# ScalarE lays a front step's mixing bias behind the copy of the fourth transform instead of ahead of the negative part

### Which function is being tuned?

```python
X = np.fft.rfft(x, axis=1)
Yr = Xr @ w_r - Xi @ w_i + b_r
Yi = Xr @ w_i + Xi @ w_r + b_i
Yr = np.sign(Yr) * np.maximum(np.abs(Yr) - lam, 0.0)
Yi = np.sign(Yi) * np.maximum(np.abs(Yi) - lam, 0.0)
y = np.fft.irfft(Y, n=x.shape[1], axis=1)
...
h = x @ w_in
P = a[0] + a[1] * h + a[2] * h2 + a[3] * h3
Q = 1.0 + np.abs(b[0]) * np.abs(h) + np.abs(b[1]) * h2
g = P / (Q + 1e-06)
return (g @ w_out).astype(np.float32)
```

### Which lines change?

In the front's loop of ScalarE, the call that lays the bias of step u moves from behind the copy of the second transform to behind the copy of the fourth transform of block u-2. Its waits and its work stay as they are, and the loop behind the front is not touched.

```diff
             for u in range(PRE + 2):
                 if u < PRE:
                     evacuate_s2(u, h_ps[0][:, u % 2, :])
-                    lay_bias(u, h_ps[1][:, u % 2, :])
                 if 1 <= u <= PRE:
                     below(u - 1, h_ps[1][:, (u - 1) % 2, :])
                 if u >= 2:
                     evacuate_s4(u - 2, (d0, d1)[u % 2][:, :])
+                if u < PRE:
+                    lay_bias(u, h_ps[1][:, u % 2, :])
                 if u in EARLY_S1:
                     g = EARLY_S1[u]
                     evacuate_s1(g, o_ps[:, g % 2, :])
```

### What did one profiled run look like?

One profiled execution on the slowest core, in us unless ns is written; L12 is line 12 of the kernel. 1 busy time (PEld: TensorE's weight loads), 2 busy tenths in 40 slices (PEclk: granted clock), 3 DMA queues, 4 the chain that ended last, 5 costly groups with the idle time before them and its releaser, 6 DMA issues.

```text
span 1406.0 us, 21581 instructions
## 1 busy us (share of the span) xinstructions
PE 1366.8 (97%) x7406; PEld 963.7 (69%) x7406; DVE 1308.3 (93%) x1630; ACT 1209.7 (86%) x1750; POOL 632.6 (45%) x417
## 2 busy tenths in 40 slices
PE   7988999999999999999999999999999999999997
PEld 3865677677777776777777776776766666666666
DVE  5676999999999989999999999999999999999998
ACT  4687998988988989888888988888888889898985
POOL 0001544444444444444445545545545555555554
PEclk9999999999999999999999999999999999999999
DMA  8986666666457656656555656555555545555453
GB/s 275 283 245 141 150 159 140 139 145 152 105 125 160 151 111 142 131 119 132 118 125 116 129 111 131 124 115 110 117 113 111 117 90 118 116 111 115 86 100 72
DMA packets 97850, 188.07 MB, mean 134 GB/s; under 512 B 11152, under 2 KB 57680, under 8 KB 97744
## 3 DMA queue, kind: packets, MB, share of 16 engines
q0 software_dynamic: 29952, 98.58, 38.3%
q1 hardware_dynamic: 67792, 88.12, 21.3%
HBM read 50.60 MB, written 37.49 MB: 63 GB/s over the span
## 4 chain that ended last, share of the span: by engine, by line
PE 75%; DVE 12%; DMA 4%; issue 3%; POOL 2%; ACT 2%; SPq 0%; ACTq 0%; POOLq 0%
PE h_ps L569 28%; PE o_ps L599 10%; PE o_ps L584 10%; PE o_ps L586 10%; PE d L484 6%; DVE den L1118 3%; PE d L546 3%; DVE num L1124 3%; DVE g_hi L1113 3%; PE d L502 2%; POOL g_lo L1203 2%; DVE num L1138 2%; DMA spec<-s_out 2%; PE d L477 2%; PE d L471 2%
## 5 line engine op out<-in xcount | busy, mean ns | idle before, releaser
L1203 POOL TENSOR_TENSOR g_lo<-num,sq 128x940 fp32r<-128x940 f32 (+1 forms) x205 | 474.3, 2314 | 65.5 <-DVE num L1124 64.1
L1195 POOL DMA_DIRECT2D den<-sq x208 | 182.5, 877 | 695.6 <-ACT sq L820 467.2
L584 PE MATMUL o_ps<-g_hi,wout_hi 128*128 128x470 f32 (+1 forms) x832 | 341.3, 411 | 2.1 <-DVE g_hi L1113 2.1
L586 PE MATMUL o_ps<-g_hi,wout_lo 128*128 128x470 f32 (+1 forms) x832 | 309.7, 373 | 0.0
L569 PE MATMUL h_ps<-yt_hi,win_hi 128*128 128x470 f16 (+1 forms) x832 | 300.7, 361 | 4.0 <-DVE num L1141 4.0
L569 PE MATMUL h_ps<-yt_lo,win_hi 128*128 128x470 f16 (+1 forms) x832 | 298.7, 359 | 0.0
L569 PE MATMUL h_ps<-yt_hi,win_lo 128*128 128x470 f16 (+1 forms) x832 | 298.7, 359 | 0.0
L1138 DVE TENSOR_TENSOR num<-h_ps,num 128x940 f32<-128x940 f32 (+1 forms) x208 | 232.4, 1117 | 32.8 <-ACT num L823 31.2
L1141 DVE SCALAR_TENSOR_TENSOR num<-num,coef,h_ps 128x940 f32<-128x940 f32 (+1 forms) x208 | 245.2, 1179 | 7.4
L1118 DVE SCALAR_TENSOR_TENSOR den<-den,g_hi 128x940 f32<-128x940 f32 (+1 forms) x208 | 250.6, 1205 | 0.2
L1113 DVE SCALAR_TENSOR_TENSOR g_hi<-num,sq 128x940 fp32r<-128x940 f32 (+1 forms) x208 | 231.7, 1114 | 0.1
(11 more groups left out here) (153 smaller groups left out, 1528.9 us busy)
## 6 DMA issues: line engine op xcount, KB each, us to landing
den<-sq POOLq DMA_DIRECT2D x200, 470.0 KB, 4.4
z_in<-spec SPq DMA_DIRECT2D x96, 128.0 KB, 3.1
spec<-s_out SPq DMA_DIRECT2D x96, 128.0 KB, 2.9
xw<-in_x SPq DMA_DIRECT2D x31, 384.0 KB, 5.1
out_t<-o_sb SPq DMA_DIRECT2D x25, 470.0 KB, 5.1
spec<-s1w SPq DMA_DIRECT2D x56, 192.0 KB, 3.3
zp_in<-spec SPq DMA_DIRECT2D x22, 480.0 KB, 5.1
inv_in<-in_inv SPq DMA_DIRECT2D x96, 64.0 KB, 2.3
```

Source lines behind the costliest of these rows:

```text
L584: pe.matmul(o_ps[:, h, 0:w], wout_hi[:, f, h * P:(h + 1) * P], g_hi[q % 3][:, j, 0:w], start=f == 0, stop=False)
L586: mm = pe.matmul(o_ps[:, h, 0:w], wout_lo[:, f, h * P:(h + 1) * P], g_hi[q % 3][:, j, 0:w], start=False, stop=False)
L1203: pool.tensor_tensor(g_lo[r % 2][:, :, 0:cols(r)], ring(num, r), ring(sq, r), ALU.mult).then_inc(n_g, 1)
```

### What were the times without the change?

| | |
|---|---|
| time, median of 3 runs | 1408.68 us (1407.75 to 1409.11) |
| profiled execution, its own time | 1407.91 us |
| its span | 1406.0 us |
| TensorE busy | 1366.8 us (97%) |
| VectorE busy | 1308.3 us (93%) |
| ScalarE busy | 1209.7 us (86%) |
| GpSimd busy | 632.6 us (45%) |
| mean DMA share, 40 to 80 us | 93% |

### What was expected?

The prediction took ScalarE, TensorE and the DMA to run near their limits in the front. A loss of 5.2 us, less about 1.5 us for stores and 0.7 us for VectorE, left +3 us: 1411.6 us, range 1408.3 to 1414.3.

### Faster or slower?

| | before | after |
|---|---|---|
| median | 1408.68 us (1406.38 to 1410.32, 11 runs) | 1412.07 us (1411.04 to 1415.49, 11 runs) |
| profiled execution, its own time | 1407.91 us | 1412.58 us |
| its span | 1406.0 us | 1410.7 us |

The account below looks back on a forecast made before the run.

Parts of the forecast that it names:

- That the change closes a ring, and which steps it slows: Front: third transform, negative part, copy of the fourth transform and bias wait in a circle; plain steps lose some 0.55 us.
- The ring's length: Front: third transform 1.31, negative part 0.46, copy 0.42, bias 0.47, semaphores roughly 0.1, together about 2.75 us.
- The number of plain steps: Front: some eight of 29 steps have neither first-stage tile nor weight copy, losing 0.55 us each.
- That steps with a first-stage tile hide it: Front: in twelve of 29 steps TensorE also works on a first-stage tile, which hides the longer way between third transforms.
- Steps with a weight copy: Front: eight steps hold a weight copy of 1.05 us; ScalarE's own work is about 2.6 us, so each loses 0.1 us.
- What the stores take up: Front: ScalarE waits 10.1 us for stores of the copies; about 1.5 us of the loss falls into those waits.
- Waits for VectorE given back: Front: the bias's 3.0 us of waits for VectorE no longer delay the negative part, worth perhaps 0.7 us.
- That the delay reaches the end whole: Behind the front: work is bound by TensorE and starts when the front ends, so all +3 us stays.
- The sum, 3 us and 1411.6 us: Whole kernel: +3 us net, 1411.6 us; chance 0.50 of slower by over 0.2%, 0.42 of within 0.2%.
- The strongest case for the other side: Front: store landings set the pace, VectorE waits return almost entirely, about 1406.0 us; faster by over 0.2% had chance 0.08.

### Why the kernel became slower, and what the prediction had right and wrong

**The cause.** The third transform of a block adds onto a bias that ScalarE has laid. Placed behind the copy of the fourth transform, the bias stands in ScalarE's queue behind the negative part too, and that waits for the third transform before. This ring takes 2.88 us, and TensorE's own work in a plain step 2.19 us, so TensorE stands idle: in the front its weight loads wait 11.7 us for the bias, where it was 2.9 us before (its matmuls 8.5 us and none). With four tiles instead of two for the copies of the fourth transform, so that no store is waited for, the same change costs 6.4 us (1404.22 to 1410.66 us). In the kernel as it is, the stores held the front back already, and part of the loss fell into their time: 3.4 us were left.

**That the change closes a ring, and which steps it slows: right.** Moving the bias changed the step's length as the ring says each time: 2.19 us with the bias ahead of the negative part, 2.51 us between the negative part and the copy, 2.88 us behind the copy, and 3.83 us behind a first-stage copy too, where the kernel took 1427.54 us. (The last is a step with a first-stage tile, 3.05 us long with the bias early.)

**The ring's length, forecast as 2.75 us: too short by 0.13 us.** The semaphores took 0.26 us (0.05 us from the bias to the first matmul, 0.21 us from the last matmul to the negative part) where 0.1 us was assumed. From the copy's start to the bias's it was 0.36 us, not 0.42 us. A plain step lost 0.69 us instead of 0.55 us.

**The number of plain steps, forecast as eight: too high.** With four tiles, five stretches between two copies lost the full 0.68 us each (10.94 to 14.36 us), those at the front's end 0.31 us in sum, and the stretch ahead of the first copy 0.35 us: 4.1 us in the traces, where 8 x 0.55 = 4.4 us was forecast. The count was too high and the loss of each too small, which nearly cancels. With the bias late in plain steps alone the kernel with four tiles took 1409.12 us, 4.9 us more than with it early.

**That steps with a first-stage tile hide it: right for the ring, incomplete for the kernel.** With four tiles a late bias in these 12 steps gave 1404.83 us against 1404.22 us. With two tiles it gave 1410.33 us against 1408.78 us: there the bias stood behind a copy that waited for its store, for 3.23 us in one step and 1.73 us in another, and TensorE waited 3.00 and 1.49 us for the bias. The Trainium skill says in "Perfetto Trace Analysis", Tensor Engine Instruction, that ScalarE's execution queue is strictly first in, first out. The trace agrees: the bias started 0.37 us after the copy that had waited those 3.23 us. The changed kernel has this once: a copy waited 1.45 us for its store, and TensorE's matmuls then 1.22 us for the bias. The prediction didn't name this second mechanism.

**Steps with a weight copy, forecast to lose 0.1 us each: mis-sized.** ScalarE's work in such a step is 2.5 to 2.6 us, and the ring made the step 2.88 to 3.02 us long, so 0.3 to 0.4 us each (one went from 2.8 to 3.25 us). With four tiles the seven stretches went from 18.89 to 20.79 us, 1.9 us, where 0.8 us for eight was forecast. The prediction put ScalarE near its limit in the whole front; it holds here (busy 17.29 of the 20 us from 80 us on) and not before (27.87 of the 40 us from 40 us on).

**What the stores take up, forecast as 1.5 us: too small.** ScalarE's waits for stores in the front fell from 10.1 to 1.9 us. The change costs 6.4 us without such waits and 3.4 us with them, so about 3 us were taken up.

**Waits for VectorE given back, forecast as 0.7 us: 0.5 us seen.** Before, the bias waited five times, 3.0 us in all, until VectorE had read the bank, and held the negative part back. These waits are gone. With four tiles the stretch with the one of 0.60 us became 0.34 us shorter (3.34 to 3.00 us) and that with the one of 0.77 us 0.16 us shorter (3.03 to 2.87 us). A like gain of 0.39 us came from elsewhere: in one step ScalarE used to idle for the first stage's matmuls ahead of a weight copy, and the late bias fills that time. Before and after:

```profile
85.54 0.59 ACT L728 ACTIVATE s1w<-o_ps 96x512 f32<-96x512 f32 x1 [0.36 <-PE o_ps L471]
```

```profile
89.40 0.48 ACT L760 ACTIVATE h_ps<-bias_sb,x_out 128x256 f32<-128x256 f32 x1
89.88 0.59 ACT L728 ACTIVATE s1w<-o_ps 96x512 f32<-96x512 f32 x1
```

It takes the next step's bias late too: with four tiles and the bias late in first-stage steps alone that stretch stayed 3.56 us, and with it late in the weight steps it was 3.17 us.

**That the delay reaches the end whole: right.** The traces are 4.82 us apart at the start of the feed-forward part and 4.73 us apart at its end, of which 1.22 us is chance from ahead of the front.

**The sum, 3 us and 1411.6 us, met the 3.4 us and 1412.07 us**, but partly by errors that cancel: the loss was larger than forecast (6.4 us against 5.2 less 0.7) and so was what the stores took up (3 us against 1.5). The strongest case for the other side, that stores set the pace nearly everywhere and swallow the ring, holds for about half of the ring's cost.

**What stays open.** How the 6.4 us split over the kinds of steps is known to 1 or 2 us only: late in one kind alone, the bias cost 4.9, 1.6 and 0.6 us in plain, weight and first-stage steps, 7.1 us in sum with one step counted twice. Whether the bias's waits for VectorE could be had back by themselves wasn't settled either: with the bias behind the negative part in those five steps alone the kernel with two tiles took 1408.54 us beside 1408.28 us.

### What carries over to other kernels?

Before an operation is moved back in an in-order queue, ask who adds onto its result, and follow the way round: if the operation now stands behind something that waits for the same consumer's last turn, the loop has a ring. Its length is a sum of rows, semaphores included, and can be set against the bounding engine's work in a step. A loss in such a ring can hide in the slack that another wait leaves, so the measured cost can understate it (here 3.4 us against 6.4 us); take the other wait away before judging. Here that was the better kernel too: two more tiles for the copies, with the bias where it was, gave 1404.22 us, by the ratio 0.33% under the kernel before.

### What did the runs show of the hardware that was not expected?

In the kernel with the bias late in first-stage steps alone, TensorE stood idle for 3.00 us at 42.5 to 45.5 us, at a granted clock of 1.00 (2.4 GHz). In the 2.8 us that followed, the granted clock was 0.54, near the lower level of 1.2 GHz. The third transform's matmuls then followed each other every 0.21 us, where they do every 0.11 us at full clock, so its 12 matmuls took 2.45 us instead of 1.32 us: the wait cost TensorE at least 1.1 us more than its own length. From 48.3 to 50 us the granted clock was 0.75, and then 1.00 again. Later in the same trace TensorE waited 1.49 us for another bias, and there the granted clock stayed at 1.00 and the matmuls at 0.11 us.
